# Prologue and slot 0 in a new order on all engines, and four sums over v made by VectorE instead of GpSimd

## The diff under test

All five queues of the prologue and of slot 0 are written in another order. The sums of four over v for the first four pairs of heads, each made by GpSimd in two additions, are made by VectorE in one reduction each. The low part of weight row 4 goes from VectorE to GpSimd. The load of v for tile 0's local attention (`first_load_v0`) moves from eleventh to fourth place in the DMA queue. On TensorE the three `local_turn` of tile 1 stand after steps 10 and 11 of `hidden_in` and step 9 of `hidden_out`, where they stood after steps 10, 11 and 12 of `hidden_out`. The diff leaves out only the declarations of the tile and the semaphore that are no longer used.

```diff
...
@@ -284,7 +282,7 @@
         y2_stored = [sem(f"y2_stored{i}") for i in range(2)]
 
 
-        LO_DVE = (4, 6, 8, 10, 12, 14)
+        LO_DVE = (6, 8, 10, 12, 14)
         LO_POOL = tuple(f for f in range(FC) if f not in LO_DVE)
 
         def lo_ready1(f):
@@ -313,17 +311,10 @@
             nc.gpsimd.tensor_tensor(qk0[:, j].rearrange("p s g -> p (s g)"), two[:, :, 0], two[:, :, 1],
                                     ALU.add).then_inc(qk0_pooled, 1)
 
-        def first_pool_v(pool, j):
-            pool.wait_ge(first_vg[j], 16)
-            pool.wait_ge(mask_done, 1)
-            if j:
-                pool.wait_ge(v0_pooled, j)
-            two = vg0[0:GH, j].rearrange("g m (t f) -> g (m t) f", f=2)
-            nc.gpsimd.tensor_tensor(pairs_v0[:].rearrange("g m t -> g (m t)"), two[:, :, 0], two[:, :, 1],
-                                    ALU.add).then_inc(pairs_v0_ready, 1)
-            pool.wait_ge(pairs_v0_ready, j + 1)
-            nc.gpsimd.tensor_tensor(vd0[:, j].rearrange("g m h d -> g (m h d)"), pairs_v0[:, :, 0],
-                                    pairs_v0[:, :, 1], ALU.add).then_inc(v0_pooled, 1)
+        def first_pool_v(dve, j):
+            dve.wait_ge(first_vg[j], 16)
+            nc.vector.tensor_reduce(vd0[:, j].rearrange("g m h d -> g (m h d)"), vg0[0:GH, j], AX_X,
+                                    ALU.add).then_inc(v0_pooled, 1)
 
         def first_masks(a):
             a.wait_ge(ident_done, 2)
@@ -991,38 +982,38 @@
             first_load(0)
             first_load(1)
             first_load_v(0)
+            first_load_v0()
             first_load(2)
+            first_load_v(1)
             first_load(3)
-            first_load_v(1)
             first_load_v(2)
+            first_load_v(3)
             weight_load(sp, 0, w1)
             local_load_qk(1)
-            first_load_v0()
             weight_load(sp, 1, w1)
             weight_load(sp, 2, w1)
+            pair_load_qk(4)
             weight_load(sp, 3, w1)
             weight_load(sp, 4, w1)
-            first_load_v(3)
-            pair_load_qk(4)
+            pair_load_v(4)
             weight_load(sp, 5, w1)
             weight_load(sp, 6, w1)
+            local_load_v(1)
             weight_load(sp, 7, w1)
-            pair_load_v(4)
-            local_load_v(1)
+            weight_load(sp, 8, w1)
             pair_load_qk(5)
-            weight_load(sp, 8, w1)
             first_room_free()
             weight_load(sp, 9, w1)
             weight_load(sp, 10, w1)
             weight_load(sp, 11, w1)
+            pair_load_v(5)
             weight_load(sp, 12, w1)
+            weight_load(sp, 13, w1)
+            weight_load(sp, 14, w1)
+            weight_load(sp, 15, w1)
             pair_load_qk(6)
-            weight_load(sp, 13, w1)
-            pair_load_v(5)
-            weight_load(sp, 14, w1)
             local_load_qk(2)
             pair_load_v(6)
-            weight_load(sp, 15, w1)
             local_load_v(2)
             output_store(0)
             pair_load_qk(7)
@@ -1142,37 +1133,34 @@
             first_pool(pool, 0)
             local_mask(pool)
             first_pool(pool, 1)
-            first_pool_v(pool, 0)
             first_pool(pool, 2)
-            first_pool_v(pool, 1)
             first_pool(pool, 3)
-            weight_lo(pool, 0, 0, w_lo_pool)
-            first_pool_v(pool, 2)
             score_mult(pool, 1, 0)
             score_mult(pool, 1, 1)
+            weight_lo(pool, 0, 0, w_lo_pool)
             score_mult(pool, 1, 2)
-            first_pool_v(pool, 3)
-            score_mult(pool, 1, 3)
             weight_lo(pool, 1, 0, w_lo_pool)
             weight_lo(pool, 2, 0, w_lo_pool)
+            score_mult(pool, 1, 3)
+            score_mult(pool, 1, 4)
             weight_lo(pool, 3, 0, w_lo_pool)
-            score_mult(pool, 1, 4)
+            weight_lo(pool, 4, 0, w_lo_pool)
             score_mult(pool, 1, 5)
             weight_lo(pool, 5, 0, w_lo_pool)
             weight_lo(pool, 7, 0, w_lo_pool)
             weight_lo(pool, 9, 0, w_lo_pool)
+            weight_lo(pool, 11, 0, w_lo_pool)
             value_mult(pool, 1, 0)
             value_mult(pool, 1, 1)
-            weight_lo(pool, 11, 0, w_lo_pool)
             value_mult(pool, 1, 2)
             value_mult(pool, 1, 3)
             value_mult(pool, 1, 4)
+            value_mult(pool, 1, 5)
             weight_lo(pool, 13, 0, w_lo_pool)
-            value_mult(pool, 1, 5)
             weight_lo(pool, 15, 0, w_lo_pool)
+            x_split_lo(pool, 1)
             score_mult(pool, 2, 0)
             score_mult(pool, 2, 1)
-            x_split_lo(pool, 1)
             score_mult(pool, 2, 2)
             score_mult(pool, 2, 3)
             score_mult(pool, 2, 4)
@@ -1303,56 +1291,56 @@
             first_exp(a, 0)
             pair_exp(a, 0)
             first_exp(a, 1)
-            weight_hi(a, 0, 0)
             pair_exp(a, 1)
             first_exp(a, 2)
+            first_split_hi(a, 0)
             pair_turn_copy(a, 1)
+            weight_hi(a, 0, 0)
+            weight_hi(a, 1, 0)
             pair_exp(a, 2)
-            first_split_hi(a, 0)
             first_exp(a, 3)
-            weight_hi(a, 1, 0)
+            pair_turn_copy(a, 2)
             first_split_hi(a, 1)
-            pair_turn_copy(a, 2)
+            weight_hi(a, 2, 0)
+            weight_hi(a, 3, 0)
             pair_exp(a, 3)
             first_split_hi(a, 2)
-            weight_hi(a, 2, 0)
+            weight_hi(a, 4, 0)
+            weight_hi(a, 5, 0)
+            weight_hi(a, 6, 0)
             pair_turn_copy(a, 3)
-            weight_hi(a, 3, 0)
-            weight_hi(a, 4, 0)
             first_split_hi(a, 3)
-            weight_hi(a, 5, 0)
-            hidden_act(a, 0, 0)
-            weight_hi(a, 6, 0)
-            hidden_act(a, 0, 1)
-            hidden_act(a, 0, 2)
-            pair_exp(a, 4)
-            hidden_act(a, 0, 3)
-            hidden_act(a, 0, 4)
             weight_hi(a, 7, 0)
             weight_hi(a, 8, 0)
-            softmax_exp(a, 1)
+            hidden_act(a, 0, 0)
+            hidden_act(a, 0, 1)
+            pair_exp(a, 4)
             weight_hi(a, 9, 0)
             weight_hi(a, 10, 0)
-            hidden_act(a, 0, 5)
-            spread_up(a, 1)
-            pair_turn_copy(a, 4)
-            hidden_act(a, 0, 6)
+            hidden_act(a, 0, 2)
             weight_hi(a, 11, 0)
             weight_hi(a, 12, 0)
+            hidden_act(a, 0, 3)
+            softmax_exp(a, 1)
+            pair_turn_copy(a, 4)
+            spread_up(a, 1)
+            hidden_act(a, 0, 4)
             weight_hi(a, 13, 0)
+            weight_hi(a, 14, 0)
+            weight_hi(a, 15, 0)
+            hidden_act(a, 0, 5)
+            hidden_act(a, 0, 6)
             hidden_act(a, 0, 7)
+            pair_exp(a, 5)
             hidden_act(a, 0, 8)
-            pair_exp(a, 5)
             hidden_act(a, 0, 9)
+            pair_turn_copy(a, 5)
             hidden_act(a, 0, 10)
             hidden_act(a, 0, 11)
-            weight_hi(a, 14, 0)
-            pair_turn_copy(a, 5)
-            weight_hi(a, 15, 0)
+            x_split_hi(a, 1)
             hidden_act(a, 0, 12)
             hidden_act(a, 0, 13)
             hidden_act(a, 0, 14)
-            x_split_hi(a, 1)
             hidden_act(a, 0, 15)
             hidden_act(a, 1, 0)
             pair_exp(a, 6)
@@ -1575,85 +1563,88 @@
             pair_max(dve, 0)
             first_norm(dve, 0)
             first_max(dve, 1)
+            first_turn_copy(dve, 0)
             pair_norm(dve, 0)
-            first_turn_copy(dve, 0)
+            first_pool_v(dve, 0)
             pair_turn_copy0(dve)
             first_norm(dve, 1)
             pair_max(dve, 1)
             first_max(dve, 2)
+            first_pool_v(dve, 1)
             first_turn_copy(dve, 1)
             pair_norm(dve, 1)
+            first_pool_v(dve, 2)
+            first_norm(dve, 2)
+            first_split_lo(dve, 0)
+            pair_max(dve, 2)
+            pair_up(dve, 0)
             first_max(dve, 3)
-            first_norm(dve, 2)
-            pair_max(dve, 2)
+            first_turn_copy(dve, 2)
+            first_pool_v(dve, 3)
             pair_norm(dve, 2)
-            first_split_lo(dve, 0)
-            pair_up(dve, 0)
             score_sum(dve, 1, 0)
             first_norm(dve, 3)
+            pair_max(dve, 3)
             first_split_lo(dve, 1)
-            pair_max(dve, 3)
-            first_turn_copy(dve, 2)
             pair_up(dve, 1)
+            first_turn_copy(dve, 3)
             score_sum(dve, 1, 1)
+            score_sum(dve, 1, 2)
             pair_norm(dve, 3)
             first_split_lo(dve, 2)
             pair_up(dve, 2)
-            first_turn_copy(dve, 3)
             pool_qk(dve, 4)
-            score_sum(dve, 1, 2)
+            pool_v(dve, 4)
+            weight_lo(dve, 6, 0, w_lo_dve)
             first_split_lo(dve, 3)
             pair_up(dve, 3)
             score_sum(dve, 1, 3)
```

(132 more changed lines are left out.)

## What the kernel has to compute

```python
q, k, v: (4, 8, 576, 64) float32

def sm_attn(qq, kk, vv):
    s = scale * np.matmul(qq, kk.transpose(0, 1, 3, 2))
    s = s - np.max(s, axis=-1, keepdims=True)
    a = np.exp(s)
    a = a / (np.sum(a, axis=-1, keepdims=True) + 1e-09)
    return np.matmul(a, vv)

q_d = q.reshape(B, H, Sd, 4, D).mean(axis=3)          # k_d and v_d in the same way
out_up = np.repeat(sm_attn(q_d, k_d, v_d), 4, axis=2)
# local attention: each position sees those less than 4 away
scores = np.where(abs(i - j) < 4, scale * (q @ k.T), -1e9)
out_local = softmax(scores) @ v
x = (out_up + out_local)                               # 2304 tokens x 512
h = np.maximum(x @ w_in1, 0.0)                         # 512 x 2048
x = (h * h) @ w_out1                                   # 2048 x 512
h = x @ w_in2
g = np.maximum(h, 0.0) + np.log1p(np.exp(-np.abs(h)))
out = g @ w_out2
```

## Where the time went without the edit

| | before |
|---|---|
| median of the runs | 900.39 us |
| the profiled execution | 899.4 us, span 897.4 us |
| TensorE (PE) busy | 877.8 us, 98% of the span |
| VectorE (DVE) busy | 629.8 us, 70% |
| ScalarE (ACT) busy | 452.7 us, 50% |
| GpSimd (POOL) busy | 453.0 us, 50% |
| chain that ended last, by engine | PE 75%, DVE 17%, POOL 3%, ACT 2% |

### Profiler output for the unedited kernel

The page is one execution under the profiler, slowest core; times in us unless marked ns, Lnnn a source line. Parts: engine busy times, 40 slices in busy tenths (PEclk is TensorE's granted clock), DMA queues, the critical chain, the costliest instruction groups (busy, mean ns, idle before and its releaser), DMA issues.

```text
span 897.4 us, 16048 instructions
## 1 busy us (share of the span) xinstructions
PE 877.8 (98%) x6259; PEld 815.6 (91%) x6259; DVE 629.8 (70%) x958; ACT 452.7 (50%) x1079; POOL 453.0 (50%) x252
## 2 busy tenths in 40 slices
PE   9999999999999999999999998999999999999997
PEld 7788999999999999999999987888889889888895
DVE  4677767766775776645155897888877887787775
ACT  6566454644546445453467544444543543455442
POOL 8779978788684976857860251433111401150000
PEclk9999999999999999999999999999999999999999
DMA  9754152321414221101389976332522353224222
GB/s 311 235 191 144 45 164 87 98 87 40 153 72 139 85 72 42 45 27 52 125 294 363 324 257 234 118 118 95 188 94 97 106 194 119 96 95 142 94 95 93
DMA packets 37915, 121.85 MB, mean 136 GB/s; under 512 B 3936, under 2 KB 11104, under 8 KB 33104
## 3 DMA queue, kind: packets, MB, share of 16 engines
q1 hardware_dynamic: 37840, 120.83, 39.1%
HBM read 97.75 MB, written 23.07 MB: 135 GB/s over the span
## 4 chain that ended last, share of the span: by engine, by line
PE 75%; DVE 17%; POOL 3%; ACT 2%; issue 2%; DMA 1%; DVEq 0%; ACTq 0%; POOLq 0%
PE bank L780 21%; PE bank L829 21%; PE bank L1878 12%; PE bank L1828 12%; DVE g_lo L1728 3%; DVE sp_err L1710 3%; DVE sp_err L1716 3%; DVE sp_exp L1721 2%; PE bank L337 2%; POOL prod L513 2%; DVE sp_err L1708 2%; DVE g_hi L1726 2%; PE bank L675 1%; POOL w_lo L858 1%; PE bank L1797 1%
## 5 line engine op out<-in xcount | busy, mean ns | idle before, releaser
L513 POOL TENSOR_TENSOR prod<-sc,vt 128x1344 f32<-128x1344 f32 x42 | 134.8, 3235 | 58.8 <-DVE sc L501 50.2
L1878 PE MATMUL bank<-wo_ring,g_hi 128*128 128x512 f32 x512 | 160.7, 395 | 1.9 <-DVE g_lo L1728 1.8
L780 PE MATMUL bank<-x_hi,w_hi 128*128 128x288 f32 x508 | 155.1, 305 | 3.6 <-DVE g_lo L818 3.6
L818 DVE TENSOR_TENSOR g_lo<-bank,g_hi 128x288 fp32r<-128x288 f32 x128 | 58.2, 456 | 135.7 <-ACT g_hi L813 135.5
L829 PE MATMUL bank<-g_hi,w_hi 128*128 128x288 f32 x512 | 151.6, 296 | 0.0
L829 PE MATMUL bank<-g_lo,w_hi 128*128 128x288 f32 x512 | 151.1, 295 | 0.0
L829 PE MATMUL bank<-g_hi,w_lo 128*128 128x288 f32 x512 | 151.1, 295 | 0.0
L780 PE MATMUL bank<-x_lo,w_hi 128*128 128x288 f32 x508 | 150.7, 297 | 0.0
L780 PE MATMUL bank<-x_hi,w_lo 128*128 128x288 f32 x508 | 150.7, 297 | 0.0
L467 POOL TENSOR_TENSOR prod<-qt,kt 128x1344 f32<-128x1344 f32 x42 | 130.5, 3119 | 21.4 <-DVE sc L474 17.9
L1399 ACT ACTIVATE sp_abs<-bank 128x512 f32<-128x512 f32 x72 | 42.5, 590 | 171.7 <-DVE bank L1738 153.0
(11 more groups left out here) (153 smaller groups left out, 1984.6 us busy)
## 6 DMA issues: line engine op xcount, KB each, us to landing
wo_ring<-wo_scratch SPq DMA_DIRECT2D x32, 1024.0 KB, 4.7
w_raw<-in_w SPq DMA_DIRECT2D x32, 512.0 KB, 5.4
qk<-in_qk_grp SPq DMA_DIRECT2D x12, 576.0 KB, 5.3
kt<-in_k_loc SPq DMA_DIRECT2D x7, 960.0 KB, 5.3
vt<-in_v_loc SPq DMA_DIRECT2D x7, 960.0 KB, 4.7
vg<-in_v_grp SPq DMA_DIRECT2D x16, 320.0 KB, 3.5
s_scratch<-s_part SPq DMA_DIRECT2D x5, 1024.0 KB, 6.2
x_scratch<-ys SPq DMA_DIRECT2D x32, 144.0 KB, 3.2
```

What stands on the lines that cost most here:

```text
L513: nc.gpsimd.tensor_tensor(dst, pb, win, ALU.mult).then_inc(prod_ready[m % 2], 1)
L780: last = nc.tensor.matmul(h_ps[f % 2][:, 0:NT], w[:, f, wc], x[:, T % 2, kc], start=(kc == 0 and i == 0), stop=(kc == KC - 1 and i == 2))
L818: nc.vector.tensor_tensor(g_lo[:, f % 2], h_ps[f % 2][:, 0:NT], g_hi[:, f % 2].bitcast(F32), ALU.subtract).then_inc(g_ready, 1)
L1878: last = nc.tensor.matmul(y_ps[m][:], g[:, n % 4, gc], wo_ring[:, k % 2, int(second), lo], start=(u == 0 and c < 2 and j == 0), stop=(u == ...
```

## On the chip

The edit cost 0.69% of the run time.

The kernel after takes 907.03 us (median of four runs, 906.85 to 907.56) where the kernel before took 900.36 us in the same comparison. The ratio is 1.0069 with a 95% interval of 1.005 to 1.0088. In medians that is 6.7 us. The profiled execution took 907.18 us, with a span of 905.3 us.

What follows compares the result with a forecast made beforehand. TensorE was taken to bound the kernel: slot 0 losing about 4.5 us in place of 6.8 gives 2.3, plus 0.5 in the prologue, about 3 us saved. Forecast 897.3 us, with 891 to 903 holding it 8 times in 10.

Steps and rivals of the forecast that it cites:

- that from slot 0 on the order did not change, and so the gain carries to the end: After slot 0: TensorE is 98% busy in an unchanged order, so the about 3 us saved carries to the end.
- That a better order can return at most 6.8 us here: TensorE at 50 to 60 and 80 to 90 us: 3.6 us waiting plus about 3.2 us clock is the most recoverable.
- That slot 0 loses about 4.5 us in place of 6.8 us: Slot 0: 2 to 3 us wait at the turn, half a microsecond early, 1 to 2 us of clock remain.
- the prediction's own reckoning of the clock: TensorE, 10 us stretches: the missing part of the granted clock times 10, (0.17 + 0.15) x 10, about 3.2 us.
- The wait early in the slot: Early in slot 0: a remaining TensorE wait of half a microsecond.
- That GpSimd's last value product ends near 86 us, 12.5 us earlier, and TensorE waits 2 to 3 us for the last sum: End of slot 0's local attention: product ends about 86 us; TensorE turns near 85, last sum lands near 87.5 us.
- The subtraction of 12.5 us: GpSimd's queue: net 4.2 us less work, 5.92 us wait removed, 2.4 us w_lo moved behind; 98.4 - 12.5 = 86 us.
- The wait at the local turn: After step 9 of slot 0: TensorE waits 2 to 3 us for the last sum before turning the local output's last third.
- That the prologue keeps its length: Prologue: 89 filler matmul calls for 90 and the same real ones, so its length stays.
- The half microsecond hoped for from the first load: Prologue: perhaps 0.5 us gained at the first load.
- The side of "slower": Early turns find GpSimd no earlier: wait from 85 to about 98 us, 13 us for 6.8; near 905 us, chance 0.21.
- The rivals: Follow-up runs' rival theories, no chance given: VectorE carries too much work in slot 0, through v sums and paired w_lo.

## Afterwards

### Why the prediction was wrong

The prediction said 897.3 us, about 3 us faster; the kernel took 907.03 us where the kernel before took 900.36 us, slower by 0.69%.

**The main cause.** Slot 0 is the 16 steps of the first tile, slot 1 those of the second. The new order puts two pieces of attention, `pair_values(5)` and `pair_scores(6)`, back to back on TensorE between slot 0 and slot 1, where the kernel before had steps of the hidden layer on either side of each. On VectorE it puts `pool_v(6)`, `pair_up(5)` and `pair_max(6)` ahead of the `g_lo` that TensorE needs next, the low part of the activations that `hidden_lo(1, 0)` makes. With these lines alone put into the kernel before, it took 907.0 us. With them alone taken out of the kernel after, it took 901.4 us. In the profiled executions the kernel after starts step 1 of `hidden_out` in slot 1 7.4 us later than the kernel before. Of these, 0.16 us were there already at step 15 of slot 0. The two pieces take 1.4 us (0.67 and 0.75 us), which the kernel before had spent earlier. Waiting takes 3.1 us: 1.81 us for `pair_up`, which stands behind `pool_v`, and 1.30 us for `g_lo`, which stands behind `pair_max`. The clock takes 2.7 us, 3.25 + 2.69 us for two steps of 1.60. The granted clock was 0.50 between 120 and 125 us, the lower of the two levels (1.2 GHz), after TensorE had been busy 1.97 us of the 5 before.

**The step that failed: that from slot 0 on the order did not change, and so the gain carries to the end.** The prediction put the waits and the clock behind slot 0 at nothing. It looked for the new kernel's waits only where the old one had them, between 50 and 100 us. The runs showed 3.1 us of waiting and 2.7 us of clock at the border of the slots. This border had no wait in the kernel before, so no row pointed to it. The description of the change does not name the two moved pieces, but the last lines of the diff show them: no step of the hidden layer stands between them, and the second waits for what VectorE makes of the first. What was once lost did carry to the end: 7.4 us at 127 us, 7.9 us in the span.

**That a better order can return at most 6.8 us here.** This bound is not what failed, but it left out a loss. The kernel before had a third wait on TensorE, 1.14 us near 100 us for the local sum:

```profile
100.93 0.52 PE L534 MATMUL bank<-ident,o 128*128 128x128 f32 x3 [1.14 <-DVE xs L544]
```

**That slot 0 loses about 4.5 us in place of 6.8 us.** This term was mis-sized. TensorE waited 8.1 us in slot 0 (1.52, 0.41, 2.13 and 4.07 us) against about 4.75 us before (1.79, 1.82 and 1.14 us). Still, slot 0 ended level. The two pieces, worth 1.3 us there, had left it, and by the prediction's own reckoning of the clock, in stretches of 10 us from 50 to 110 us, it lost 1.7 us to it where the kernel before lost 3.4 us. The wait early in the slot, expected to be half a microsecond, was 1.52 us. The largest wait, 4.07 us, was for a `g_lo` behind two low parts of weights on VectorE. The prediction gave VectorE's low parts no price in the new order; here two took 8.12 us. Undoing the moves at the border left 901.4 us, and moving these two low parts apart as well brought 898.1 us.

**That GpSimd's last value product ends near 86 us, 12.5 us earlier, and TensorE waits 2 to 3 us for the last sum.** The product ended at 92.5 us (89.42 + 3.12), 6 us earlier. The relief of GpSimd's queue did not arrive where it was needed: its first value product began at 68.42 us instead of 70.23. One reason is the load of q for tile 1. Without the v sums GpSimd came to its first score product early and then stood idle until that load had landed:

```profile
23.26 6.04 POOL L458 TENSOR_TENSOR prod<-qt,kt 128x1344 f32<-128x1344 f32 x2 [6.25 <-DMA qt<-in_q_loc]
```

In the kernel before this product began at 22.74 us, so the sums that left the queue made nothing earlier here. The order also puts nine low parts ahead of the value products in place of seven. Later GpSimd waited 3.08 us for a VectorE sum that stood behind the same two low parts of weights. The subtraction of 12.5 us took GpSimd's queue as if it ran alone, though every product waits for VectorE to empty one of two buffers. The wait at the local turn did not come, since TensorE was late itself.

**That the prologue keeps its length.** Step 1 of slot 0 starts at 48.79 us, 0.02 us later than before. That it is so close is chance: in the four profiled executions with the new prologue the first wait in slot 0 ended between 51.60 and 52.66 us, and in the two with the old one at 55.60 and 57.45 us. With the v sums put back on GpSimd, TensorE waited 5.23 us in the prologue behind one low part on VectorE, and step 1 began at 53.8 us. So the number of filler matmuls alone does not fix the length. The half microsecond hoped for from the first load did not show in the start of step 1.

**The side of "slower".** The prediction gave it 0.21 and placed it at 905 us, by early turns that find GpSimd no earlier than before. The number was near by luck. TensorE had no wait at its turns, and at the border of the slots it waited for VectorE alone.

**The rivals.** That VectorE has too much work does not hold for the border: it had been idle 6.17 us when `pool_v(6)` began. Nor are the moved v sums needed for the loss: the kernel before, with its v sums on GpSimd, took 907.0 us with the lines at the border alone. Putting the v sums back in the kernel after left 907.7 us, but says less, since that run lost 5 us in its prologue. What stays open is how much of the 898.1 us of the best run is due to the v sums or the early load of v; neither was tried alone in that order.

### What to carry to other kernels

When a queue is rewritten, walk through each place where an engine hands a piece to another and waits for the answer, and see that independent work of at least the round trip lies between; here a piece of 0.7 us was followed by a wait of 1.8 us for the answer. Look above all at the borders between stages, where the old profile shows no wait because the old order had none. On the answering engine, put what is asked for ahead of what is not, and check all the queues that the late piece passes through: with VectorE's order mended alone the kernel still took 904.7 us, since the wait moved to ScalarE's queue. And before work is taken off a queue to make it earlier, look whether the next entry can start: GpSimd, relieved of the v sums, waited 6.25 us for a load. Do not queue a VectorE instruction with two inputs in SBUF ahead of something that TensorE waits for, while GpSimd is busy; one took up to 7.86 us here in place of 1.21 us.

### What the runs showed of the hardware

A `tensor_tensor` of VectorE with both inputs in SBUF and an instruction of GpSimd took turns: where they met, one took its usual time, the other that and a wait. The low part of 128x1024 took 1.21 us where GpSimd was idle, in the run with the v sums back on GpSimd. In the kernel after, two low parts in a row, the first issued 0.2 us after the start of a GpSimd product, took 4.06 and 4.14 us. The two products, of about 3.1 us each by themselves, took 3.18 and 4.11 us. A low part issued within 0.4 us of a product's start could also go first. It then took 1.21 us, and the product 4.47 us (at 44 us in the kernel after) or 4.31 us (in the run with the low parts apart). A softmax `tensor_tensor` of 128x126 took 0.29 us at one place and 2.05 us beside GpSimd's low parts. The reductions over the products (1.53 to 1.57 us) and `g_lo`, which has one input in PSUM (0.44 to 0.47 us), kept their time wherever they stood in slot 0. The Trainium skill, page SBUF — State Buffer, section Who interferes with whom, states this: a VectorE instruction with two SBUF inputs contends with a GpSimd instruction that reads SBUF, and a reduction never does. The trace agrees.

How long the wait gets was not foreseen by the prediction. With two low parts in a row the second did not profit from the first's turn: GpSimd's next product came in between, and each of the two waited out one product. With the v sums back on GpSimd, one low part took 7.86 us and ended 1.1 us after the third of the GpSimd instructions that it overlapped. So one such instruction can wait out more than one of GpSimd's. When it does and when it goes first, the runs do not settle; GpSimd's start times in the trace are rough.

The granted clock did not follow the length of a wait alone. A wait of 2.1 us near 64 us left the clock at 1.00 in the stretch of 60 to 70 us in the kernel after, and at 0.83 in the same stretch with the moves at the border undone, where the queues up to there are the same. With VectorE's order mended TensorE waited 0.61, 1.58 and 0.59 us at the border and kept 1.00 from 115 to 130 us; with 1.81 and 1.30 us it fell to 0.50. Nor did a lower clock always cost its time: in the run at 0.83 TensorE came later to its longest wait, and that wait shrank from 4.07 to 2.58 us, since the `g_lo` it waited for was no later. So a sum that charges the clock behind a wait, as the prediction's did, can be off by its whole charge, here 1.7 us (0.17 of 10 us) in the one place and 2.7 us in the other.
